# Attention with q and k laid out transposed, a transposed output turned back beside the routing logits, and routing by batch

### What does this kernel compute?

```python
scores = scale * np.matmul(q, k.transpose(0, 1, 3, 2))
cum = np.cumsum(np.log(np.clip(f, 0.0001, 1.0)), axis=-1)
decay = cum[:, :, :, None] - cum[:, :, None, :]
scores = np.where(causal, -1000000000.0, scores + decay)
attn = np.exp(scores - np.max(scores, axis=-1, keepdims=True))
attn = attn / (np.sum(attn, axis=-1, keepdims=True) + 1e-09)
x = np.matmul(attn, v)            # -> (2304, 512)
# layer 1: logits from normalised x and normalised expert_emb over tau
# layer 2: logits = x @ w_gate
expert_idx = np.argmax(logits, axis=1)
out[mask] = gate_w[mask, None] * (np.maximum(x[mask] @ w1[e], 0.0) @ w2[e])
```

### What was edited?

q and k come from the host with the head size on the partitions, v padded and with its column of ones, the embeddings transposed. Each is loaded twice, to both halves of the partitions, and split into a leading part and a rest there. Operand buffers are three deep instead of two. All 32 heads are unrolled. Query tiles begin with the one of 64. The product with v has v as its stationary operand and gives the output transposed; ScalarE copies it, and one product for each tile with an identity beside the normalised embeddings turns it back and gives this head's share of the routing logits. Rows of x stay in SBUF by batch (the squares are taken there), and routing is done for a batch of five tiles at a time, beside the heads of the next batch; the last batch is routed behind the attention.

```diff
-            def turn_qk(a, pairs):
-                for t in range(QT):
-                    mm = pe.transpose(tr_ps[:, t * P:t * P + K], qk_s[a][0:K, t].rearrange("p c d -> p (c d)"),
-                                      ident[0:K, 0:K])
-            def weighted(a, qt):
-                for t in range(qt + 1):
-                    mm = pe.matmul(o_ps[0:M, qt, :], probT[0:K, c:c + M], v_s[a][0:K, t, :], start=(t == 0),
-                                   stop=(t == qt))
+        Q_TILES = [(0, LR)] + [(LR + t * P, LR + (t + 1) * P) for t in range(FT)]
+            def by_query(h, j):
+                q0, q1 = Q_TILES[j]
+                cuts = (0, S // 2, S) if q1 == S else (0, q1)
+                for lo, hi in zip(cuts, cuts[1:]):
+                    mm = pe.matmul(o, qB[a][0:CUM + 2, q0:q0 + P], kB[a][0:CUM + 2, lo:hi], start=True,
+                                   stop=(S_PASSES == 1 and not diag))
+                    if S_PASSES == 2:
+                        mm = pe.matmul(o, qA[a][:, q0:q0 + P], kA[a][:, lo:hi], start=False, stop=not diag)
...
+            def weighted(h, t):
+                k0 = t * P
+                cuts = (0, P, S) if t == 0 else (k0, S)
+                for lo, hi in zip(cuts, cuts[1:]):
+                    col = PT_AT[t] + lo - k0
+                    mm = pe.matmul(ps[0:D + 1, OT_AT + lo:OT_AT + hi], v_s[h % 3][:, t, :], probT[:, col:col + hi - lo],
+                                   start=(t == 0), stop=(t == QT - 1 or hi == P))
+            def back(h):
+                for t in range(QT):
+                    mm = pe.matmul(back_ps[:, t, :], o_t[:, t * P:(t + 1) * P], i_emb[:, h % H, :], start=True, stop=True)
...
+            for h in range(HEADS):
+                pe.wait_ge(row_ready, h + 1)
+                by_key(h, 0)
+                by_key(h, 1)
+                if h > 0:
+                    pe.wait_ge(ot_done, h)
+                    back(h - 1)
+                if more:
+                    operands(n)
+                    by_query(n, 4)
+                pe.wait_ge(exps_done, QT * h + 1)
+                by_key(h, 2)
+                weighted(h, 0)
+                by_key(h, 3)
+                if more:
+                    if h > 0:
+                        pe.wait_ge(norm_done, h)
+                    by_query(n, 3)
+                    pe.wait_ge(mins_done, QT * n + 1)
+                    by_query(n, 2)
+                pe.wait_ge(exps_done, QT * h + 2)
+                weighted(h, 1)
+                by_key(h, 4)
+                if more:
+                    by_query(n, 1)
+                    pe.wait_ge(mins_done, QT * n + 2)
+                    by_query(n, 0)
+                weighted(h, 2)
+                if more:
+                    pe.wait_ge(mins_done, QT * (n + 1))
+                    minima_row(n)
+                weighted(h, 3)
+                weighted(h, 4)
...
+            def leading_q(h):
+                act.mul(qA[h % 3][:], q_raw[h % 2][:], SCALE).then_inc(q_hi, 1)
+            def keep_ot(h):
+                act.copy(o_t[:, 0:S], ps[0:D + 1, OT_AT:OT_AT + S]).then_inc(ot_done, 1)
...
+            def leading_k(h):
+                dve.tensor_copy(kA[h % 3][:, 0:S], k_raw[h % 2][:]).then_inc(k_hi, 1)
+            def norm(h):
+                link(dve.tensor_scalar_add(o_r[:, 0, :], back_ps[:, :, D], 1e-9))
+                link(dve.reciprocal(o_r[:, 1, :], o_r[:, 0, :]))
+                link(dve.tensor_tensor(part, back_ps[:, :, D + 1:BW], r.to_broadcast([P, QT, E]), ALU.mult))
+                dve.tensor_tensor(o_rows[b % 2][:, :, hh * D:(hh + 1) * D], back_ps[:, :, 0:D],
+                                  r.to_broadcast([P, QT, D]), ALU.mult).then_inc(norm_done, 1)
+                if hh > 0:
+                    link(dve.tensor_tensor(lg_raw[:, lo:lo + QT, :], lg_raw[:, lo:lo + QT, :], lg_part[:], ALU.add))
...
+            for h in range(HEADS):
+                if h > 0:
+                    norm(h - 1)
+                if n < HEADS:
+                    mins(n, 4)
+                if m < HEADS:
+                    leading_k(m)
+                if n < HEADS:
+                    mins(n, 3)
+                    mins(n, 2)
+                if m < HEADS:
+                    rest_q(m)
+                if n < HEADS:
+                    mins(n, 1)
+                    mins(n, 0)
+                if m < HEADS:
+                    rest_k(m)
+                if b > 0 and hh == 5:
+                    choose_batch(b - 1)
+                if b > 0 and hh == 6:
+                    read_ranks(b - 1)
+                    enter_batch(b - 1)
```

More of the change, by code:

```diff
@@ L50, in attention_moe_moe @@
     LR = S - FT * P
+    SP_ = QT * P
+    GT = B * QT
     DC = DM // P
@@ L264, in attention_moe_moe @@
         block = ctx.enter_context(nc.Block())
[L266 to L284, removed]
         def val(eng, x):
@@ L370, in _, with load_qk @@
-            sp.wait_ge(s_pool, 4)
-            for m in range(2):
-                sp.dma_start(tab[m].rearrange("(p r) c -> p r c", p=P), tinit[:]).then_inc(s_init, 16)
+            sp.dma_start(logf, f_h).then_inc(s_f, 16)
+            def load_qk(h):
+                a = h % 2
+                for side in range(2):
+                    sp.dma_start(q_raw[a][side * D:(side + 1) * D, :], q_h[h]).then_inc(q_in[a], 16)
+                    sp.dma_start(k_raw[a][side * D:(side + 1) * D, :], k_h[h]).then_inc(k_in[a], 16)
@@ L374, in load_weights, with load_c, load_v @@
+            def load_c(h):
+                for part in range(2):
+                    sp.dma_start(kB[h % 3][CUM + part:CUM + part + 1, 0:S].bitcast(F32),
+                                 cum_hl[h:h + 1, part, :].bitcast(F32)).then_inc(c_in[h % 3], 16)
+            def load_v(h):
+                sp.dma_start(v_s[h % 3][:].rearrange("p t c -> p (t c)"), v_h[h]).then_inc(v_in[h % 3], 16)
             def load_weights(mix, x, used=None, chunks=range(CH)):
@@ new lines, in _ @@
+            load_qk(0)
+            load_qk(1)
+            load_v(0)
+            sp.dma_start(emb_s[:].rearrange("d h e -> d (h e)"), emb_t).then_inc(s_ins, 16)
+            sp.dma_start(tau_s[:], tau).then_inc(s_ins, 16)
+            sp.dma_start(wg_s[:], wg.rearrange("(c p) e -> p c e", p=P)).then_inc(s_ins, 16)
+            load_v(1)
+            sp.wait_ge(s_dve, 1)
+            sp.wait_ge(s_cum, 1)
+            load_c(0)
+            load_c(1)
+            for h in range(HEADS):
+                if h + 2 < HEADS:
+                    sp.wait_ge(q_lo, h + 1)
+                    sp.wait_ge(k_lo, h + 1)
+                    sp.wait_ge(q_cp, h + 1)
+                    sp.wait_ge(k_cp, h + 1)
+                    load_qk(h + 2)
+                    if h > 0:
+                        sp.wait_ge(t_done[QT - 1], h)
+                    load_c(h + 2)
+                    if h > 0:
+                        sp.wait_ge(pv_done, h)
+                    load_v(h + 2)
+                if h == 0:
+                    sp.dma_start(x1[TOK:TOK + 1, :], zrow[:]).then_inc(s_init, 16)
+                    sp.dma_start(y1[TOK:TOK + 1, :], zrow[:]).then_inc(s_init, 16)
+                    sp.wait_ge(s_pool, 2)
+                    for m in range(2):
+                        sp.dma_start(tab[m].rearrange("(p r) c -> p r c", p=P), tinit[:]).then_inc(s_init, 16)
+                if h >= HEADS - 2 * H and (h - HEADS) % 2 == 0:
+                    c = (h - (HEADS - 2 * H)) // 2
+                    load_weights(0, 0, chunks=range(c, c + 1))
+                if h % HALF == 0 and h > 0:
+                    sp.wait_ge(norm_done, h)
+                    store_rows((h - 1) // H, (h - 1) % H // HALF)
@@ L465, in banks @@
-            def banks(col, lo, hi):
-                while lo < hi:
-                    w = min(hi - lo, 512 - col % 512)
-                    yield col, lo, lo + w
-                    col, lo = col + w, lo + w
-            def product(col, rows, lo, hi, stat, mov, mask):
-                r0, r1 = rows
-                M = r1 - r0
-                for c, l, h in banks(col, lo, hi):
-                    diag = l <= r0 < h
-                    for n in range(2):
-                        mm = pe.matmul(ps[0:M, c:c + h - l], stat[n][:, r0:r1], mov[n][:, l:h], start=(n == 0),
-                                       stop=(n == 1 and not diag))
-                    if diag:
-                        mm = pe.matmul(ps[0:M, c + r0 - l:c + r0 - l + M], mask[0][0:M, 0:M], mask[1][0:M, 0:M],
-                                       start=False, stop=True)
-                return mm
@@ new lines, in by_key @@
+            def by_key(h, t):
+                a = h % 3
+                k0 = t * P
+                cuts = (0, S // 2, S) if t == 0 else (k0, S)
+                for lo, hi in zip(cuts, cuts[1:]):
+                    col = T_AT[t] + lo - k0
+                    diag = lo == k0
+                    o = ps[:, col:col + hi - lo]
```

(218 more changed lines are left out.)

759 lines of the change are left out of this document (250 added, 509 removed).

### Where does the old version spend its time?

How to read it: one execution, slowest core, us unless ns; L and a number is a source line. 1 busy time by engine, 2 the same in 40 slices (tenths; PEclk the granted TensorE clock), 3 DMA queues, 4 the chain that set the end, 5 groups by cost and what they waited for, 6 DMA issues and landing times.

```text
span 1037.1 us, 18847 instructions
## 1 busy us (share of the span) xinstructions
PE 980.9 (95%) x5875; PEld 803.4 (77%) x5876; DVE 549.1 (53%) x1404; ACT 433.7 (42%) x749; POOL 231.3 (22%) x302
## 2 busy tenths in 40 slices
PE   5999999999999996699999999998799999999996
PEld 4777777777777786488888888886688888888885
DVE  5555545444444444376747677674366325525534
ACT  3444445444444433344424554351255225525532
POOL 4111111111111117323322232221221112112211
PEclk9999989888888867799999999999799999999998
DMA  3233522222222220654425355441256415334200
GB/s 91 47 104 89 146 75 71 69 56 56 56 62 67 62 90 3 236 189 169 149 83 194 105 187 178 163 163 62 63 199 216 156 42 197 129 117 151 88 31 21
DMA packets 109930, 114.83 MB, mean 111 GB/s; under 512 B 68614, under 2 KB 77830, under 8 KB 109908
## 3 DMA queue, kind: packets, MB, share of 16 engines
q1 hardware_dynamic: 99364, 89.43, 27.5%
q0 software_dynamic: 10256, 25.06, 7.5%
q10 hardware_dynamic: 288, 0.07, 0.0%
HBM read 99.55 MB, written 18.13 MB: 113 GB/s over the span
## 4 chain that ended last, share of the span: by engine, by line
PE 91%; DMA 2%; issue 2%; POOL 2%; DVE 2%; POOLq 0%; SPq 0%; ACT 0%; DVEq 0%; ACTq 0%
PE ps L757 24%; PE ps L728 23%; PE ps L480 14%; PE ps L520 12%; PE ps L527 7%; PE ps L483 3%; PE ps L461 2%; PE ps L532 2%; POOL table L1325 1%; PE ps L510 1%; DMA xg<-x,ent_next 1%; PE ps L549 1%; DMA table<-entry 1%; PE ps L570 1%; DMA ent_tab<-table 0%
## 5 line engine op out<-in xcount | busy, mean ns | idle before, releaser
L1122 DVE TENSOR_TENSOR wlo<-stage,whi 128x1024 fp32r<-128x1024 f32 x136 | 159.5, 1220 | 36.8 <-ACT whi L845 35.5
L520 PE MATMUL ps<-v_s,probT 128*128 128x65 f32 (+2 forms) x960 | 139.5, 288 | 0.0
L845 ACT CAST whi<-stage 128x1024 fp32r<-128x1024 f32 x136 | 133.2, 1056 | 0.0
L796 ACT ACTIVATE probT<-ps 128x576 f32<-128x576 f32 (+4 forms) x160 | 64.5, 436 | 155.5 <-PE ps L483 89.0
L976 DVE TENSOR_REDUCE smin<-ps 64x1 fp32r<-64x576 f32 (+4 forms) x160 | 83.9, 541 | 81.0 <-PE ps L483 80.5
L520 PEld LDWEIGHTS ps<-v_s,probT 128*128 128x128 f32 (+2 forms) x960 | 118.9, 194 | 9.8
L896 ACT ACTIVATE h_s<-ps 128x512 f32<-128x512 f32 x44 | 26.3, 599 | 224.4 <-PE ps L728 224.4
L728 PE MATMUL ps<-whi,xT_hi 128*128 128x512 f32 x352 | 97.0, 398 | 3.0 <-DVE xT_lo L1157 3.0
L757 PE MATMUL ps<-whi,hT_hi 128*128 128x512 f32 x352 | 99.7, 405 | 0.0
L757 PE MATMUL ps<-whi,hT_lo 128*128 128x512 f32 x352 | 99.1, 403 | 0.0
L728 PE MATMUL ps<-wlo,xT_hi 128*128 128x512 f32 x352 | 96.4, 396 | 0.0
(11 more groups left out here) (188 smaller groups left out, 1578.0 us busy)
## 6 DMA issues: line engine op xcount, KB each, us to landing
stage<-in_moe_w SPq DMA_DIRECT2D x128, 512.0 KB, 4.4
qk_s<-in_q SPq DMA_DIRECT2D x34, 128.0 KB, 2.2
qk_s<-in_k SPq DMA_DIRECT2D x34, 128.0 KB, 2.3
v_s<-in_v SPq DMA_DIRECT2D x32, 128.0 KB, 2.2
x<-o_pair SPq DMA_DIRECT2D x16, 256.0 KB, 2.3
xr<-x POOLq DMA_DIRECT2D x11, 256.0 KB, 2.9
xr_g<-x SPq DMA_DIRECT2D x7, 256.0 KB, 3.1
table<-entry POOLq DMA_INDIRECT x42, 2.1
```

Source lines behind the costliest of these rows:

```text
L520: mm = pe.matmul(o_ps[0:M, qt, :], probT[0:K, c:c + M], v_s[a][0:K, t, :], start=(t == 0), stop=(t == qt))
L796: act.activation(probT[0:M, PT_AT[t]:PT_AT[t] + w], ps[0:M, col:col + w], ACT.Exp, scale=-1.0).then_inc(exps_done, 1)
L845: act.copy(whi[b][:, c, :], stage[:, c, :]).then_inc(w_hi[c], 1)
L1122: dve.tensor_tensor(wlo[b][:, c, :], stage[:, c, :], whi[b][:, c, :].bitcast(F32), ALU.subtract).then_inc(w_lo[c], 1)
```

### How long did it take before?

| | |
|---|---|
| time, median | 1034.25 us |
| span of the profiled execution | 1037.1 us |
| TensorE busy over the span | 980.9 us (95%) |
| VectorE, ScalarE, GpSimd busy | 53%, 42%, 22% |
| chain that ended last | PE 91% |
| key products of the first head begin | 25.4 us |
| output of the last head is copied | 377.8 us |
| first scatter of routing entries in the chain | 388.3 us |
| rows for the first expert tile are turned | 423.4 us |
| granted clock 60 to 120 us, 240 to 300 us | 1.00, 0.84 |

### What was predicted before the run?

TensorE was taken to bound the attention stage. From 1034 us, 58 were subtracted for attention ending earlier and 15 for routing behind it, giving 961; the prediction was 962 us, range 930 to 1000.

### Faster or slower?

Faster: a run takes 5.2% less time than it did.

The kernel after takes 979.11 us (median of 4 runs, 977.83 to 981.08) against 1034.53 us before: ratio 0.9475, 95% interval 0.9448 to 0.9501. One of the four runs of before, 1053.16 us, was in a slower state of the chip and is left out of the ratio.

What follows compares the result with a forecast made beforehand.

Steps and rivals of the forecast that it cites:

- The narrower head: Attention loop, per head on TensorE: 9.65 - 0.7 - 0.5 - 0.7 + 1.1, about 8.8 us, with waits 9.2 us.
- 0.4 us of waits: Attention head: shorter products after the row of minima hide less of its copy, adding 0.4 us.
- turning the output back: Added work per attention head on TensorE: ten passes of 73 columns at 0.11 us, 1.1 us.
- mostly full clock: Attention loop: transpositions and logits of routed tiles leave it, so TensorE's clock, 0.83 in the routed stretch, should mostly be full.
- The rival that the clock stays low: Attention: only the clock stays at 0.83, total about 1010 us; no chance of its own given.
- one price for all heads: Attention: 9.2 us per head after 26 us of start, so attention ends at 320 us, 58 earlier.
- VectorE as what might hold TensorE up: Attention: VectorE's added work delays query products through shared banks; 12 us a head, about 1051 us; slower overall 0.07.
- The start: Ahead of the attention heads: 26 us of start assumed in the sum.
- The part behind the attention: Last output to last landing of routing entries: took 35.6 us, 15 us saved.
- Five scatters: Routing behind the attention: only five of 18 scatters remain, 7 us instead of 25.
- normalisation, choice and ranks: Routing behind the attention: about 14 us beside the remaining scatters.
- The expert tiles: Last stage, behind routing: stay as they are, no saving forecast.

### Why was the prediction right in direction and range, and 17 us too low?

**Main cause.** The kernel fell from 1034.5 to 979.1 us, and its profiled span by 60.7 us, because the 32 heads of the attention need 50.7 us less (352.4 to 301.7 us) and the routing behind them 17.0 us less; the start gave back 5.9 and the expert tiles 1.1. Over 30 of the heads, routing in the old loop had cost 43.2 us, 18.0 in instructions and 25.2 in a TensorE clock that fell to half, and the heads themselves became 0.68 us shorter, 18.5 us in sum. Against that the new kernel lost 18.1 us to the order of ScalarE's work.

**The narrower head held.** It was put at 8.8 us of work and 0.4 us of waits, 9.2 us; it measured 8.97 us, with a wait of 0.28 us for the row of minima and the 1.1 us that were reckoned for turning the output back.

**The clock came back, and the routed stretch was the place.** The prediction expected mostly full clock because the fall had begun with routing. With routing in the old loop begun three pairs later, heads stayed at 9.65 us and the clock at 1.00 until then; with the products of the logits alone left out of the old loop, the clock was 1.00 to the end of the loop and 30 heads took 295.1 instead of 330.8 us. But the reason is not the narrow passes as such: put into the new loop they left the clock at 1.00, and with the transpositions beside them it was 0.97 where the old loop had 0.86. What the old loop had besides is not shown: 30 narrow passes with v per head are one candidate, and another is TensorE's wait of 0.23 us in each routed pair until VectorE has read the logits, which vanished with them; eight of the nine falls began 1.0 to 2.0 us behind such a wait. The Trainium skill ("TensorE: Matmul & The Clock Gate", Part 4: PE-mode transpose) says that transpositions do not count as busy in the way products do. The run without the logits, with five transpositions in a head and four more in a routed pair, still had a clock of 1.00, so they were not enough here. The same page (Part 1, on a second failure mode) describes a clock that swings because TensorE idles briefly between groups. The last batch of the new kernel agrees, with 1.41 us of idle time and then half clock. The old loop was busy for 254.7 of 257 us; its short waits fit that account, but the new loop kept a clock of 1.00 with a wait of 0.28 us in every head, so idling alone does not explain the falls. The rival that the clock stays low did not come up. The prediction priced it at 1010 us; by its own sum, with 9.2 / 0.83 = 11.1 us a head, it is 1022.

**The step that failed: one price for all heads.** The prediction took 9.2 us for each of 32 heads, 294 us, and they took 301.7; attention ended at 333.0 us instead of 320. It named VectorE as what might hold TensorE up, and the profile shows no wait of TensorE for VectorE between 31 and 334 us. It was ScalarE: squares of the batch before, the exponentials of the logits and a 1.03 us split of weights stood in its queue ahead of the copy of the transposed output, TensorE waited up to 1.41 us to turn the output back, and heads in the last batch took up to 13.8 us at a clock that fell to half. With this work moved to the middle of the head (and the exponentials one head later), every head took 8.97 us and the kernel 960.1 us. That this is the predicted time is partly luck: its heads are 0.2 us shorter than forecast, 7 us in sum, and its start 5 us longer. Of the 17 us by which the forecast was too low, 12 lie in the stages. The other 5 are no stage: the sum subtracted from the median of before what it had read in a profiled execution that was slower, so that 60.7 us less in the profiles were 55.4 in the medians.

**The start was mis-sized.** 26 us were reckoned to the first key products, 31.3 measured. VectorE fills the constant rows of three operand buffers, 3.1 us each, before it turns to the cumulative sums, and the first score products wait for those. With two fills moved behind them the key products began at 25.1 us. The score products of the start also run at half clock, from 21.2 to 31.4 us, and with the fills moved from 15.1 to 25.3; what that costs no run shows.

**The part behind the attention held.** 15 us less were forecast between the last output and the first expert tile, 17.0 less measured. Five scatters took 6.3 us where 7 were forecast and 18 had taken 25, and normalisation, choice and ranks 11.5 us instead of the 14 forecast. The expert tiles stayed as they were.

### What carries over to other kernels?

A head's steady price is not the price of all heads: list what other stages hang into an in-order engine (squares, weight splits) and see whether it stands ahead of an instruction that the bound engine waits for; put it where that engine has slack. When the bound engine looks fully busy, read the granted clock of its stretches before pricing a change: small work in the old loop cost more in clock (25.2 us) than in instructions (18.0). Constants filled ahead of the first dependent chain are paid in full.

### What was not expected of the hardware?

In the old loop the clock fell to half in stretches of mostly 6.8 us, one in nine of eleven routed pairs of heads, while TensorE was busy for 19.77 of 20 us; leaving out eight passes of 8 columns per pair (0.95 us of work), and with them a wait of 0.23 us, ended this. Eight such passes in every second head of the new loop, whose heads have gaps of 0.28 us and windows busy to 96%, did nothing to the clock. The busier loop was the one that lost the clock, so the busy share of the profile did not tell which would keep it. Waits alone did not tell it either: 0.23 us came just before falls in the old loop, 0.28 and 0.47 us in the new one did nothing, and 1.41 us was followed by half clock.
